# Gate stage: product accumulators swap banks per unit, units 0 and 1 interleaved, GpSimd's work moved to VectorE

**Profile.** The page is one execution under the profiler, slowest core; times in us unless marked ns, Lnnn a source line. Parts: engine busy times, 40 slices in busy tenths (PEclk is TensorE's granted clock), DMA queues, the critical chain, the costliest instruction groups (busy, mean ns, idle before and its releaser), DMA issues.

```text
span 349.2 us, 7118 instructions
## 1 busy us (share of the span) xinstructions
PE 329.2 (94%) x2838; PEld 293.4 (84%) x2838; DVE 220.6 (63%) x504; ACT 167.0 (48%) x411; POOL 153.8 (44%) x144
## 2 busy tenths in 40 slices
PE   6898999999999999999999996889989899999995
PEld 5776888889988998889999995777878789899874
DVE  5787886342259941454858565877697768758562
ACT  3687887554331432437006014656726464636342
POOL 7568697666269998008910009081377000000000
PEclk9999999999999999999999999899999999999999
DMA  7876777000313100533000000000000003100004
GB/s 251 221 231 223 257 251 271 1 4 5 118 28 124 45 0 2 168 137 118 0 3 0 0 0 3 0 0 2 0 0 2 0 0 122 60 1 2 0 0 181
DMA packets 9024, 24.71 MB, mean 71 GB/s; under 512 B 1184, under 2 KB 1184, under 8 KB 8992
## 3 DMA queue, kind: packets, MB, share of 16 engines
q1 hardware_dynamic: 8992, 24.26, 21.3%
HBM read 21.11 MB, written 3.15 MB: 69 GB/s over the span
## 4 chain that ended last, share of the span: by engine, by line
PE 70%; DVE 12%; DMA 7%; ACT 6%; issue 3%; SPq 1%; ACTq 0%; DVEq 0%
PE bank L1048 20%; PE bank L1049 20%; PE bank L1050 20%; DVE cbuf L942 6%; DMA vw<-in_vw 4%; PE bank L1039 3%; PE bank L1026 2%; DVE cbuf L948 2%; PE bank L1006 2%; DMA kT<-in_k 2%; ACT cbuf L712 2%; DVE hbuf L933 1%; ACT cbuf L717 1%; ACT hbuf L703 1%; PE bank L1098 1%
## 5 line engine op out<-in xcount | busy, mean ns | idle before, releaser
L942 DVE SCALAR_TENSOR_TENSOR cbuf<-hbuf,cw,cbuf 128x768 f32<-128x768 f32 x32 | 40.7, 1272 | 13.0 <-ACT cbuf L712 12.7
L1048 PE MATMUL bank<-B_h,A_h 128*128 128x384 f32 x112 | 39.5, 353 | 9.4 <-DVE hbuf L933 4.7
L625 ACT ACTIVATE P<-P,nmax 128x120 f32<-128x120 f32 x96 | 36.7, 384 | 14.8 <-DVE nmax L836 14.8
L1050 PE MATMUL bank<-B_h,A_l 128*128 128x384 f32 x112 | 38.3, 342 | 0.0
L1049 PE MATMUL bank<-wo2l,hg_h 128*128 128x512 f32 x96 | 37.8, 393 | 0.0
L1048 PEld LDWEIGHTS bank<-B_h,A_h 128*128 128x128 f32 x112 | 21.5, 192 | 13.6 <-DVE hbuf L933 5.0
L1050 PE MATMUL bank<-wsT_h,vn_l 128*128 128x384 f32 x96 | 32.1, 334 | 0.0
L1048 PE MATMUL bank<-wsT_h,vn_h 128*128 128x384 f32 x96 | 32.1, 334 | 0.0
L1049 PE MATMUL bank<-wsT_l,vn_h 128*128 128x384 f32 x96 | 32.1, 334 | 0.0
L513 POOL TENSOR_TENSOR P<-P,rinv 128x480 f32<-128x480 f32 x24 | 23.6, 986 | 19.0 <-DVE rinv L824 18.7
L836 DVE CUSTOM_DVE_ANT_0 P<-bank,mask 128x120 f32<-128x120 f32 x96 | 21.3, 278 | 9.8 <-PE bank L1016 9.4
(11 more groups left out here) (138 smaller groups left out, 902.2 us busy)
## 6 DMA issues: line engine op xcount, KB each, us to landing
vw<-in_vw SPq DMA_DIRECT2D x16, 288.0 KB, 4.1
kT<-in_k SPq DMA_DIRECT2D x8, 384.0 KB, 4.8
qT<-in_q SPq DMA_DIRECT2D x8, 384.0 KB, 3.9
out<-obuf SPq DMA_DIRECT2D x12, 256.0 KB, 2.3
stage<-in_wsT SPq DMA_DIRECT2D x6, 384.0 KB, 3.0
stage<-in_w SPq DMA_DIRECT2D x4, 512.0 KB, 3.4
wo2r<-in_wo SPq DMA_DIRECT2D x4, 512.0 KB, 5.3
wi_most<-in_w_in SPq DMA_DIRECT2D x3, 512.0 KB, 5.3
```

The lines of the kernel that those rows point to most:

```text
L625: a.activation(P[:, i % NP_, j, :], P[:, i % NP_, j, :], ACT.Exp, bias=nmax[:, c:c + 1], scale=-1.0, accum_out=rsum[:, c, 0:1]).then_inc(e ...
L942: vv.scalar_tensor_tensor(out=c, in0=h[:, t:t + S], scalar=cw[:, t * GC + gc:t * GC + gc + 1], in1=c, op0=ALU.mult, op1=ALU.add).then_inc( ...
L1048: t_.matmul(dst, lhs[0](c), rhs[0](c), start=first, stop=False, skip_group_check=more)
L1050: ins = t_.matmul(dst, lhs[1](c), rhs[0](c), start=False, stop=last, skip_group_check=more)
```

**Starting point.**

| what | value |
|---|---|
| median of 3 runs | 349.64 us (349.44 to 350.57) |
| the profiled execution, its own time | 350.99 us |
| the profiled execution, span of its records | 349.2 us |
| TensorE busy | 329.2 us, 94% |
| VectorE busy | 220.6 us, 63% |
| ScalarE busy | 167.0 us, 48% |
| GpSimd busy | 153.8 us, 44% |
| chain that ended last, TensorE's share | 70% |
| the same chain, VectorE's share | 12% |

**Reference program.**

```python
def _moe_ref(x, w_in, w_spatial, b_spatial, w_out):
    h = np.maximum(x @ w_in, 0.0)
    u, v = (h[..., :d_ff // 2], h[..., d_ff // 2:])
    ...
    v_s = np.einsum('ts,bsd->btd', w_spatial, v_n) + b_spatial[None, :, None]
    gated = u * v_s
    return (gated @ w_out).astype(np.float32)

def _moe2_ref(x, w_in, conv_w, w_out):          # x [2, 768, 512], w_in [512, 1024], w_out [1024, 512]
    h = np.maximum(x @ w_in, 0.0)
    ...
    for k in range(K):                          # K = 3
        conv_out += conv_w[k][None, None, :] * hp[:, k:k + S, :]
    gate = 1.0 / (1.0 + np.exp(-conv_out))
    return (h * gate @ w_out).astype(np.float32)
```

**Patch.** Product accumulators are no longer fixed to banks 6 and 7: their roles swap with each unit, and unit 1 uses banks 4 and 5, which no output step needs until later. `t1`, `a16` and `a167` become double. TensorE interleaves the products of units 0 and 1, the output steps of rows 0 to 2 come later, and in the last unit one output step is moved behind the products. VectorE takes over batch 1's differences and low parts and half of the low parts of w_out; the other half is split before the gate stage on ScalarE and GpSimd. GpSimd does nothing in the gate stage. Low parts of batch 0 are made two at a time, sooner. Buffers are laid out anew.

```diff
+        product_order = [(0, "P1"), (0, "P6"), (0, "P2"), (0, "P7"), (1, "P1"), (0, "P5"), (0, "P4"), (1, "P6"), (0, "P3"),
+                         (1, "P2"), (1, "P7"), (1, "P5"), (1, "P4"), (1, "P3")]
+        product_order += [(u, name) for u in range(2, NU) for name in names]
...
+        def in_role(u, k):
+
+            return bank[4 + k] if u == 1 else bank[6 + (k + u) % 2]
...
@@ gpsimd
-            wo2_low(0)
-            wo2_low(1)
-            pool.wait_ge(gated, 2 * B * FC)
-            pool.wait_ge(ring_done, done_count(LAST_S1))
-            b1_less(T1, B12, B11)
-            b1_less(T3, B22, B12)
-            wo2_low(2)
-            wo2_low(3)
-            pool.wait_ge(T1_ready, 1)
-            b1_less(T2, B22, T1)
-            b1_low(0)
-            b1_low(1)
-            pool.wait_ge(T1_ready, 3)
-            pool.wait_ge(product_done, product(HC - 1, "P6"))
-            b1_less(T4, B21, T2)
-            pool.wait_ge(T1_ready, 4)
-            for n in range(2, 7):
-                b1_low(n)
@@ scalar
+            wo2_top(0)
+            wo2_top(1)
             act.wait_ge(gated, 2 * FC)
             act.wait_ge(ring_done, done_count(LAST_S0))
             for o in B0_ORDER:
@@ vector
-                        if b == 1 and j % (2 * FC) >= 1:
-                            b0_low(j % (2 * FC) - 1)
+                        if b == 1:
+                            for low in {1: (0,), 2: (1, 2), 3: (3, 4), 4: (5, 6)}.get(j % (2 * FC), ()):
+                                b0_low(low)
+                            if j % (2 * FC) == 5:
+                                b1_less(T1, B12, B11)
...
+            b1_less(T3, B22, B12)
+            b1_less(T2, B22, T1)
+            add(0, "a16")
+            b1_less(T4, B21, T2)
+            add(0, "a167")
+            b1_low(0)
+            add(0, "c22")
+            b1_low(1)
+            add(0, "c21")
+            add(1, "a16")
+            b1_low(2)
+            add(0, "c12")
+            convolve(0, 1)
+            add(1, "a167")
+            convolve(0, 2)
+            add(1, "c22")
+            add(1, "c21")
+            gate(0)
+            add(1, "c12")
+            convolve(1, 1)
+            gated_low(0)
+            add(2, "a16")
...
+                if u == HC - 1:
+                    wo2_low(2)
                 if u < NU:
                     add(u, "a167")
...
+                if u == HC - 1:
+                    wo2_low(3)
+                    b1_low(5)
@@ tensor
                 if name == "P1":
-                    pe.wait_ge(*(in_bank[6] if u == 0 else (sum_ready, summed(u - 1, "c12"))))
+                    pe.wait_ge(*(in_bank[6 - 2 * u] if u < 2 else (sum_ready, summed(*((0, "c12") if u == 2 else (u - 1, "c21"))))))
                 elif name == "P6":
-                    pe.wait_ge(*(in_bank[7] if u == 0 else (sum_ready, summed(u - 1, "c21"))))
+                    pe.wait_ge(*(in_bank[7 - 2 * u] if u < 2 else (sum_ready, summed(*((0, "c21") if u == 2 else (u - 1, "c12"))))))
...
-            for u in range(NU):
+            gate_in(0, "P1")
+            gate_in(0, "P6")
+            gate_in(0, "P2")
+            gate_in(0, "P7")
+            gate_in(1, "P1")
+            gate_in(0, "P5")
+            gate_in(0, "P4")
+            gate_in(1, "P6")
+            gate_in(0, "P3")
+            gate_in(1, "P2")
+            gate_in(1, "P7")
+            gate_in(1, "P5")
+            gate_in(1, "P4")
+            gate_in(1, "P3")
+            gate_in(2, "P1")
+            gate_in(2, "P6")
+            gate_out(0, 0)
+            gate_out(0, 1)
+            gate_in(2, "P2")
+            gate_in(2, "P7")
+            gate_out(1, 0)
...
+            for u in range(3, NU - 1):
                 gate_in(u, "P1")
                 gate_in(u, "P6")
-                if u >= 2:
-                    gate_out(2 * u - 3, 0)
+                gate_out(2 * u - 3, 0)
...
+            gate_in(NU - 1, "P5")
+            gate_in(NU - 1, "P4")
+            gate_out(2 * NU - 5, 1)
+            gate_in(NU - 1, "P3")
+            for g in range(2 * NU - 4, 2 * NU):
                 gate_out(g, 0)
                 gate_out(g, 1)
```

More of the change, by code:

```diff
@@ L117, in attention_mixer_program @@
             [("kT", [128, NQB, S + 2 * WINDOW], fp32)],
-            [("T0_raw", [128, 4, 2, HS], fp32), ("B0_h", [128, 7, 2, HS], f32r)],
-            [("T0_l", [128, 4, 2, HS], f32r)])
+            [("T0_raw", [128, 4, 2, HS], fp32), ("B0_h", [128, 7, 2, HS], f32r),
+             ("T1_raw1", [128, 2, HS], fp32)],
+            [("T0_l", [128, 4, 2, HS], f32r), ("to_T1_l1", [128, 7, 2, HS], fp32), ("T1_l1", [128, 2, HS], f32r)],
+            [("obuf_0", [128, DM], fp32), ("to_obuf", [128, 4 * HS - DM], fp32), ("obuf_most", [128, 3, DM], fp32)])
         (qT, P, pT, mask, asel, psel, wi_last, w2_h, w2_l, woT_h, woT_l, A_h, gm0, wo2r2, wo2r3,
@@ L141, in attention_mixer_program @@
         gm, uT = [gm0, gm1], [uT0, uT1]
-        wo2_raw, wo2_l = [wo2r0, wo2r1, wo2r2, wo2r3], [wo2l0, wo2l1, wo2l2, wo2l3]
-        wo2_h = [wo2_ha[:, 1, :], wo2_hb[:, 1, :], wo2_ha[:, 0, :], wo2_hb[:, 0, :]]
+        obuf = [obuf_0[:, :]] + [obuf_most[:, n, :] for n in range(3)]
+        WO2_ORDER = (2, 0, 3, 1)
+        wo2_raw = {c: r[:, :] for c, r in zip(WO2_ORDER, (wo2r0, wo2r1, wo2r2, wo2r3))}
+        wo2_l = {c: r[:, :] for c, r in zip(WO2_ORDER, (wo2l0, wo2l1, wo2l2, wo2l3))}
+        wo2_h = {c: r for c, r in zip(WO2_ORDER, (wo2_hb[:, 0, :], wo2_hb[:, 1, :], wo2_ha[:, 0, :], wo2_ha[:, 1, :]))}
         A11, A12, A22, S1, S2, S3, S4 = range(7)
@@ L152, in b_raw @@
                 return gm[b][:, o, :, :]
-            if b == 1 and o != T4:
-                return T1_raw[:, o - T1, :, :]
-            return T0_raw[:, (o if b == 0 else T2) - T1, :, :]
+            if b == 1:
+                return T1_raw1[:, :, :] if o == T1 else T1_raw[:, o - T2, :, :]
+            return T0_raw[:, o - T1, :, :]
         def b_low(b, o):
@@ L159, in b_low @@
                 return [gl0, gl1][b][:, o, :, :]
-            if b == 1 and o != T4:
-                return T1_l[:, o - T1, :, :]
-            return T0_l[:, (o if b == 0 else T2) - T1, :, :]
+            if b == 1:
+                return T1_l1[:, :, :] if o == T1 else T1_l[:, o - T2, :, :]
+            return T0_l[:, o - T1, :, :]
         def b_high(b, o):
@@ L316, in attention_mixer_program @@
                     ("P5", 0, S1, T1, True), ("P4", 1, A22, T4, False), ("P3", 0, S4, B22, False)]
-        order_of = {name: n for n, (name, *_) in enumerate(PRODUCTS)}
-        SUMS = {"a16": 0, "a167": 1, "c22": 2, "c21": 3, "c12": 4}
-        RELUS = {"c11": 0, "c22": 1, "c21": 2, "c12": 3}
+        names = [name for name, *_ in PRODUCTS]
+        product_order = [(0, "P1"), (0, "P6"), (0, "P2"), (0, "P7"), (1, "P1"), (0, "P5"), (0, "P4"), (1, "P6"), (0, "P3"),
+                         (1, "P2"), (1, "P7"), (1, "P5"), (1, "P4"), (1, "P3")]
+        product_order += [(u, name) for u in range(2, NU) for name in names]
+        sum_order = [(0, "a16"), (0, "a167"), (0, "c22"), (0, "c21"), (1, "a16"), (0, "c12"), (1, "a167"), (1, "c22"),
+                     (1, "c21"), (1, "c12")]
+        sum_order += [(u, name) for u in range(2, NU) for name in ("a16", "a167", "c22", "c21", "c12")]
+        relu_order = [(0, "c11"), (0, "c22"), (0, "c21"), (1, "c11"), (0, "c12"), (1, "c22"), (1, "c21"), (1, "c12")]
+        relu_order += [(u, name) for u in range(2, NU) for name in ("c11", "c22", "c21", "c12")]
         A_ORDER = (A11, S2, A12, S3, S1, A22, S4)
         B0_ORDER = (B11, T2, B21, T3, T1, T4, B22)
-        B1_HIGH = (B11, T3, T2, B21, B22, T1, T4)
-        B1_LOW = (B11, T3, T2, B21, T1, T4, B22)
-        WO2_ORDER = (2, 0, 3, 1)
+        B1_ORDER = (T1, B11, T3, T2, B21, B22, T4)
         def product(u, name):
-            return len(PRODUCTS) * u + order_of[name] + 1
+            return product_order.index((u, name)) + 1
         def summed(u, name):
-            return len(SUMS) * u + SUMS[name] + 1
+            return sum_order.index((u, name)) + 1
         def relued(u, name):
-            return len(RELUS) * u + RELUS[name] + 1
+            return relu_order.index((u, name)) + 1
+        def in_role(u, k):
+            return bank[4 + k] if u == 1 else bank[6 + (k + u) % 2]
         def gate_row(g):
@@ L398, in _ @@
             sp.dma_start(b_bc[:, :], bass.AP(b_spatial.tensor, b_spatial.offset, [[0, 128], [1, S]])).then_inc(b_in, 16)
-            for c in range(GC // 2):
-                if c == 2:
+            for n, c in enumerate(WO2_ORDER):
+                if n == 2:
                     sp.wait_ge(ring_done, done_count(LAST_W))
-                sp.dma_start(wo2_raw[c][:, :], w_out2[c]).then_inc(wo2_in[c], 16)
+                sp.dma_start(wo2_raw[c], w_out2[c]).then_inc(wo2_in[c], 16)
             for b in range(B):
@@ L540, in _ @@
                                 op=ALU.subtract).then_inc(Al_ready, 1)
-            def wo2_low(n):
+            for n in range(2):
```

(197 more changed lines are left out.)

25 lines of the change are left out of this document (13 added, 12 removed).

**After the run.** Faster: a run takes 3.5% less time than it did.

| | before | after |
|---|---|---|
| median, us | 349.54 (348.93 to 350.57) | 337.53 (335.85 to 338.67) |
| ratio, with 95% interval | 1 | 0.965 (0.960 to 0.970) |
| profiled execution, span | 349.2 us | 335.1 us |
| gate stage in the profiled execution | 141.8 us | 129.8 us |

What follows compares the result with a forecast made beforehand. TensorE was taken to bound the gate stage; of 12 to 13 us lost there 3 would remain and 10 to 11 be gained, so 349.6 - 11 = 338.6 us, range 335.5 to 343.5.

Steps and rivals of the forecast that it cites:

- the hole between units 0 and 1: Gate stage: TensorE waits 3.3 us for the VectorE sum that empties a product bank unit 1 needs.
- TensorE bounds the stage and loses some 12 us there: Gate stage: about 6 us lost from 214 to 224 us, 4.4 from 236 to 276, perhaps 2 at the ends.
- 3 us of waits: Gate stage after the change: about 2 us of waiting left, mostly before the first output step, plus 1 unforeseen on VectorE.
- TensorE needs another unit's products, on other banks, to fill its waits in units 0 and 1: Units 0 and 1: different banks and interleaving give TensorE the other unit's product while a sum is made; hole 3.3 us.
- The same sum stood behind a convolution tap, and GpSimd made that worse: VectorE's queue: the bank-emptying sum follows a tap, which takes 2.10 us beside GpSimd, 1.01 us with GpSimd idle.
- The dip of the clock is part of the hole: 214 to 224 us: 20 matmuls issued, about 6 us lost, at a granted clock of 0.83.
- VectorE can carry 12 us more: Gate stage to unit 3's end: VectorE, with some 13 us added, has some 49 us against TensorE's 52; fits tightly.
- The rival in the forecast: VectorE's longer queue holds sums behind convolutions in units 0 to 3, 4 us per unit; about 352 us; slower 0.03.
- One more output step is left for the tail: End of the gate stage, where the last convolutions run: one more output step for TensorE; no separate size given.

**Why the prediction was right, and where its reasons were off.**

The forecast was 338.6 us (335.5 to 343.5), and 337.53 us was measured, 12.0 us faster than before.

The main cause is that GpSimd and VectorE no longer work side by side in the gate stage: silence of GpSimd alone, in the old order, shortened the stage by 6.8 of the 12.0 us, and without it the new order brought nothing. The remaining 5.2 us are the new order's, above all the hole between units 0 and 1. In these traces an instruction of VectorE with two inputs in SBUF takes up to two or three times as long while GpSimd runs one of its own: before the change taps beside GpSimd took 1.66, 2.10 and 2.88 us, and after it 1.01 us each. Four measurements show that this carries the gain:

- With GpSimd's work put back beside VectorE and the new order kept, the kernel took 349.96 us, ratio 0.998 (0.994 to 1.002): nothing was left of the gain.
- With 14 subtractions on GpSimd whose results nothing uses, added to the changed kernel, it took 346.08 us, and the gate stage grew from 129.8 to 137.8 us. So it isn't a wait for GpSimd's results; nor does the profile of the kernel before, or of the one with GpSimd's work put back, show a wait in the gate stage that a result of GpSimd ended.
- With GpSimd silent and the old order kept (its share of the work left out), the stage fell from 141.8 to 135.0 us.
- VectorE took over 11.9 us of work within the stage and was busy no longer: 96.7 us of the stage before, 96.5 us after.

One thing stays open in the first of them: GpSimd's queue with the new order is not the one of the kernel before, and its bursts fall in other places. No run had GpSimd's old schedule with the new order, so how much of the loss is due to the places isn't known.

Point by point:

- *TensorE bounds the stage and loses some 12 us there, 6 of them between 214 and 224 us and 4.4 between 236 and 276 us.* Right. The stage shortened by 12.0 us. The forecast kept 3 us of waits, and only 1.1 us remained as waits of TensorE; this is the term that was mis-sized, by 1.9 us. A slip of the sum hid most of that: 12 to 13 us lost less 3 that remain are 9 to 10 us gained, and the forecast wrote 10 to 11 and took off 11. By its own terms it would have been 339.6 to 340.6 us, inside its range but 2 to 3 us above the measured time. That the result lies only 1.1 us below 338.6 is in part luck.
- *TensorE needs another unit's products, on other banks, to fill its waits in units 0 and 1.* This reason failed. With the two units one after the other in banks 6 and 7, but with the roles of the banks swapping and with the last sum of unit 0 ahead of its first tap in VectorE's queue, the kernel took 339.53 us, its stage was 0.9 us longer than with the whole change, and TensorE issued 53 matmuls from 214 to 224 us, as many as with it. What closes the hole, with GpSimd silent, is that the next unit's first product no longer waits for a sum that stands behind a tap: the swap lets it wait for the last but one sum, and the last one stands ahead of the tap. The two weren't tried apart.
- *The same sum stood behind a convolution tap, and GpSimd made that worse.* Right, and now sized. With GpSimd silent in the old order, TensorE still waited 2.65 us there instead of 3.30, and the clock of 214 to 224 us stayed at 0.83. 5.2 us of the stage lie between this kernel and the changed one: 3.5 us of waits, of which 0.6 us in the tail, and an estimated 1.7 us for the clock. This hole is thus most of the order's part of the gain.
- *The dip of the clock is part of the hole.* The forecast counted missing matmuls, which takes the clock in. It is no small part: at a granted clock of 0.83, some 1.7 of 10 us are lost (an estimate). In the kernel with GpSimd put back TensorE waited 3.2 us at about 224 us, and the next 12 us ran at 0.72, with 41 matmuls instead of 60 while it was busy for 11.37 us. At 0.72, some 3.4 of 12 us are lost (an estimate), as much again as the wait itself.
- *VectorE can carry 12 us more.* Right, and largely because its own instructions got shorter, as forecast. The differences and low parts cost 0.95 us as forecast, the splits of w_out 1.22 us. It was tight: 13.26 of 14 us busy from 236 to 250 us. The rival in the forecast, sums held up behind VectorE's longer queue, did not come about (its 4 us in each of four units would give 353 to 354 us, not the 352 it states), but it is what was seen as soon as GpSimd did idle work in the changed kernel: VectorE 12.00 of 12 us busy and TensorE waiting 2.38 us for a low part.
- *One more output step is left for the tail.* The wait of 0.60 us before the last but one row's output step is gone. No run took this part alone.

Silence gives 6.8 us in the old order, and its opposite, idle work of GpSimd, costs 8.0 us in the new one. With GpSimd's work put back the order gives next to nothing: 349.96 us with the new order and 348.70 us with units 0 and 1 in turn in banks 6 and 7, against 350.45 us for the kernel before, run beside them. The two gains can't simply be added. That the order pays only once VectorE keeps up is the reading that fits these times; the places of GpSimd's bursts, which also differ, may have a part in it.

The Trainium skill, page "SBUF — State Buffer", section "Who interferes with whom", says that a DVE instruction with two SBUF inputs contends with a GpSimd instruction that reads SBUF, and that PE and ACT wait on no one. The traces agree: the sum with one input in a bank stayed at 0.54 to 0.56 us beside GpSimd and ScalarE's first tap at 0.94 us, while taps, gates and low parts, with both inputs in SBUF, took up to two or three times as long.

**What to carry to other kernels.**

Work on GpSimd isn't free for a VectorE that reads two inputs from SBUF beside it: here 33 us of it made VectorE's taps, gates and low parts 11.2 us longer, nearly as much as the 11.9 us that VectorE took for what it took over. Before moving work between the two, compare the mean of the same VectorE instruction in stretches with and without GpSimd. And where a bank is freed by a sum, put that sum ahead of long elementwise work in its engine's queue before reaching for other banks or an interleaving of units.

**What the hardware showed that I had not expected.**

- GpSimd is slowed too, but less. The same low part took 1.84 us where VectorE ran no tap or gate and up to 2.57 us beside taps and gates, while VectorE's taps went from 1.01 to 3.15 us. In the kernel before, VectorE's instructions cost 11.2 us more in the stage, and GpSimd's eleven differences and low parts, 23.9 us, an estimated 3.7 us more than at 1.84 us each.
- Two equal amounts of GpSimd work did not hurt equally. The idle subtractions, 28 us of them in one row from the start of the stage, cost 8.0 us; 26 us of real work in bursts cost 13.1 us (142.9 against 129.8 us), although VectorE was also relieved of 11.9 us. One burst met the two taps ahead of unit 3's first sum, and that late sum became a wait of 5.38 us in a stretch of 12 us at a granted clock of 0.72; an earlier one delayed a low part, for 3.2 us of waiting and 12 us more at 0.72.
